# Down products with the activated tiles as the stationary operand

**Profiler page.** How to read it: one execution, slowest core, us unless ns; L and a number is a source line. 1 busy time by engine, 2 the same in 40 slices (tenths; PEclk the granted TensorE clock), 3 DMA queues, 4 the chain that set the end, 5 groups by cost and what they waited for, 6 DMA issues and landing times.

```text
span 1179.1 us, 26199 instructions
## 1 busy us (share of the span) xinstructions
PE 1174.1 (100%) x10423; PEld 1050.0 (89%) x10423; DVE 873.3 (74%) x1336; ACT 635.8 (54%) x1107; POOL 46.1 (4%) x44
## 2 busy tenths in 40 slices
PE   9999999999999999999999999999999999999998
PEld 8899998998998889988899998888889888888887
DVE  8898787868778686786867769677696776865565
ACT  6657456464563645636455463654636545364565
POOL 7240000000000000000000000000000000000000
PEclk9999999999999999999999999999999999999999
DMA  7311030110202002020020300203002030100001
GB/s 233 100 51 56 3 78 1 39 42 5 75 1 61 19 8 73 1 69 11 9 71 1 76 5 11 69 1 79 1 14 66 2 79 1 21 26 2 14 1 28
DMA packets 80273, 44.29 MB, mean 38 GB/s; under 512 B 54708, under 2 KB 70962, under 8 KB 80048
## 3 DMA queue, kind: packets, MB, share of 16 engines
q1 hardware_dynamic: 80032, 42.62, 14.1%
q10 hardware_dynamic: 144, 0.20, 0.0%
HBM read 30.99 MB, written 11.80 MB: 36 GB/s over the span
## 4 chain that ended last, share of the span: by engine, by line
PE 99%; DMA 0%; SPq 0%; DVE 0%; ACT 0%; issue 0%
PE up_pair L1154 37%; PE acc L1173 25%; PE up_pair L1161 18%; PE acc L1180 17%; DMA window<-in_x_dram 0%; PE acc L1154 0%; PE acc L1466 0%; PE acc L1467 0%; PE acc L1459 0%; PE acc L1460 0%; PE acc L1461 0%; PE acc L1546 0%; PE acc L1161 0%; PE up_pair L1590 0%; PE up_pair L1546 0%; DVE out_rows L829 0%
## 5 line engine op out<-in xcount | busy, mean ns | idle before, releaser
L1154 PE MATMUL up_pair<-in_hi,up_hi 64*128 64x512 f32 x1268 | 351.1, 387 | 0.0
L1154 PE MATMUL up_pair<-in_hi,up_lo 64*128 64x512 f32 x1272 | 351.0, 386 | 0.0
L1154 PE MATMUL up_pair<-in_lo,up_hi 64*128 64x512 f32 x1268 | 350.4, 386 | 0.0
L1173 PE MATMUL acc<-hid_lo,dn_hi 64*128 64x512 f32 x874 | 337.5, 386 | 0.0
L1173 PE MATMUL acc<-hid_hi,dn_hi 64*128 64x512 f32 x874 | 337.5, 386 | 0.0
L1180 PE MATMUL acc<-hid_lo,dn_tail 64*128 64x512 f32 x874 | 337.5, 386 | 0.0
L1173 PE MATMUL acc<-hid_hi,dn_lo 64*128 64x512 f32 x874 | 337.5, 386 | 0.0
L1180 PE MATMUL acc<-hid_hi,dn_tail 64*128 64x512 f32 x874 | 337.4, 386 | 0.0
L953 DVE SCALAR_TENSOR_TENSOR hidden<-hidden,up_pair 128x512 f32<-128x512 f32 x251 | 172.4, 687 | 185.6 <-ACT hidden L632 185.5
L958 DVE TENSOR_TENSOR hid_lo<-hidden,hid_hi 128x512 fp32r<-128x512 f32 x439 | 306.4, 698 | 2.0 <-ACT hid_hi L639 1.5
L632 ACT ACTIVATE hidden<-up_pair,half_col 128x512 f32<-128x512 f32 x251 | 172.9, 689 | 208.9 <-DVE hid_lo L958 146.8
(11 more groups left out here) (190 smaller groups left out, 1424.2 us busy)
## 6 DMA issues: line engine op xcount, KB each, us to landing
window<-in_x_dram SPq DMA_DIRECT2D x24, 288.0 KB
window<-in_x_dram SPq DMA_DIRECT2D x16, 384.0 KB, 4.3
out_dram<-out_rows SPq DMA_DIRECT2D x360, 16.0 KB, 1.5
turned_dram<-in_turned SPq DMA_DIRECT2D x56, 96.0 KB, 3.9
out_main<-turned_dram SPq DMA_DIRECT2D x14, 256.0 KB, 2.8
in_tail<-turned_dram SPq DMA_DIRECT2D x28, 128.0 KB, 3.0
stage<-in_moe_w_out_dram SPq DMA_DIRECT2D x7, 384.0 KB, 3.4
taps<-in_weight_gen_dram SPq DMA_DIRECT2D x1, 1344.0 KB, 6.2
```

Of the source, the lines that this page charges most:

```text
L1154: return nc.tensor.matmul(dst[:, :], w[lane[half], col:col + P], a[lane[half], :], start=first and product == 0, stop=False)
L1173: return nc.tensor.matmul(sums_of(i, n)[0], w[lane[half], k, :], a[lane[half], n % RING, :], start=half == LOW and product == 0 and k == 0 ...
```

**Timings so far.**

| what | value |
|---|---|
| time, median of 3 | 1180.81 us (1180.63 to 1181.18) |
| profiled execution | 1180.89 us, span 1179.1 us |
| PE busy | 1174.1 us (100%), 10423 products |
| PEld busy | 1050.0 us (89%), 10423 loads |
| DVE busy | 873.3 us (74%) |
| ACT busy | 635.8 us (54%) |
| POOL busy | 46.1 us (4%) |
| granted TensorE clock | 1.0 of full speed over the span |

**Task.**

```python
def _attn_ref(x, weight_gen):            # x (2, 4096, 192), weight_gen (2, 4096, 8, 7)
    w = softmax(weight_gen, axis=-1)     # 7 taps for each of 8 heads
    # causal window of 7 rows: out[b,s,h,g] = sum_k w[b,s,h,k] * x_pad[b,s+k,h,g]
    ...

def _moe_ref(x, w_gate, w_val, w_out):   # 192 -> 1536 -> 192
    g = x @ w_gate
    silu = g * (1.0 / (1.0 + np.exp(-g)))
    val = x @ w_val
    return (silu * val @ w_out).astype(np.float32)

def _moe2_ref(x, w_in, w_out):           # 192 -> 2048 -> 192
    h = x @ w_in
    relu6 = np.clip(h + 3.0, 0.0, 6.0)
    g = h * relu6 / 6.0
    return (g @ w_out).astype(np.float32)

def reference(**kwargs):
    x = _attn_ref(...).reshape(B * S, D)     # 8192 tokens, D = 192
    return _moe2_ref(_moe_ref(x, ...), ...)
```

**Modification.** The activated tile (128 hidden features by 128 tokens) becomes the stationary operand, and the down weights, 192 output features wide, stream. The sums have tokens on partitions: four groups of 128 tokens, two to a bank. The output is copied to `out_rows` by ScalarE and stored in one transfer. The sums of layer 1 are turned in squares by VectorE and go through DRAM to become `mid_main` and `mid_tail`. `period`'s calls are the same up to names. The diff, cut to its core:

```diff
-        dn_hi = {1: sb("dn1_hi", [P, N1, P], F32R), 2: sb("dn2_hi", [P, N2, P], F32R)}
-        dn_lo = {1: sb("dn1_lo", [P, N1, P], F32R), 2: sb("dn2_lo", [P, N2, P], F32R)}
-        dn_tail = {1: sb("dn1_tail", [P, N1, P], F32R), 2: sb("dn2_tail", [P, N2, P], F32R)}
+        dn = {1: sb("dn1", [P, N1, 2 * D], F32R), 2: sb("dn2", [P, N2, 2 * D], F32R)}
...
+            def bring_mid(b):
+                by_feature = mid_dram.rearrange("(e f) (t c) -> f e t c", f=SQ, c=P)
+                for t in range(STEPS):
+                    sp.dma_start(by_feature[:, :, t, :],
+                                 mid_turned[t * SQ:(t + 1) * SQ, :].rearrange("f (e c) -> f e c", c=P)
+                                 ).then_inc(s_mid_dram, 16)
+                sp.wait_ge(s_mid_dram, (b + 1) * STEPS * 16)
+                sp.dma_start(mid_main[:, :], mid_dram[0:P, :]).then_inc(s_mid_cols, 16)
+                for half in halves:
+                    sp.dma_start(mid_tail[half, :], mid_dram[P:D, :]).then_inc(s_mid_cols, 16)
...
+            def take_rows(b, bank):
+                if bank == 0:
+                    act.wait_ge(s_down, tile_no(b + 1, TILES - 1) + 1)
+                    wait(act, s_stored, b * STORES)
+                nc.scalar.copy(out_rows[:, bank * ROWS:(bank + 1) * ROWS], bank_sums(2, bank)).then_inc(s_out_rows, 1)
...
-            def sum_tail(b):
-            def fold_output(b):
-            def turn_output_main(b):
-            def turn_output_tail(b):
...
+            def turn_mid(b, bank):
+                if bank == 0:
+                    dve.wait_ge(s_down, tile_no(b, N1 - 1) + 1)
+                nc.vector.transpose(
+                    mid_turned[:, :].rearrange("p (e b q) -> p e b q", b=P // SQ, q=SQ)[:, :, 2 * bank:2 * bank + 2, :],
+                    bank_sums(1, bank).rearrange("p (b e q) -> p e b q", b=2, q=SQ)).then_inc(s_mid_turned, 1)
...
-            def down_main(half, i, n, product):
-            def down_tail(half, i, n, product):
...
+            def sums_of(i, n, c):
+                pair = acc_pair[1 if n < N1 or i == BLOCKS else 2]
+                return pair[:, c // 2, c % 2 * D:(c % 2 + 1) * D]
+
+            def down(rows, i, n, c, product, opens=False, closes=False):
+                y, k, tiles = layer_tile(n)
+                tokens = (hid_hi, hid_hi, hid_lo)[product][rows, n % RING, c * P:(c + 1) * P]
+                part = slice(D, 2 * D) if product == 1 else slice(0, D)
+                return nc.tensor.matmul(sums_of(i, n, c), tokens, dn[y][rows, k, part],
+                                        start=opens and k == 0 and c % 2 == 0 and product == 0,
+                                        stop=closes and k == tiles - 1 and c % 2 == 1 and product == 2)
+
+            def down_half(i, n, low_bank):
+                for c in range(2):
+                    for product in range(3):
+                        down(lane[LOW], i, n, 2 * low_bank + c, product, low_bank == 0, low_bank == 1)
+                        mm = down(lane[HIGH], i, n, 2 - 2 * low_bank + c, product, low_bank == 0, low_bank == 1)
+                return mm
...
             def gated_step(i, n, p, di, d):
                 at = number[i, "gated", n]
                 up_begin(at)
                 may_finish_downs()
-                down_tail(LOW, di, p, 0)
-                down_main(HIGH, di, p, 0)
-                down_tail(LOW, di, p, 1)
-                down_main(HIGH, di, p, 1)
+                finish_down(di, p)
                 pe.wait_ge(s_halves, at + 1)
                 tail_weights_ready(i, n)
...
+                for k in range(6):
+                    low_up(at, k)
+                    high_up(at, k)
...
                 may_begin_down(di, d)
-                down_main(LOW, di, d, 0)
-                high_up(at, 5)
-                down_main(LOW, di, d, 1)
-                down_tail(HIGH, di, d, 0)
-                down_main(LOW, di, d, 2)
-                down_tail(HIGH, di, d, 1).then_inc(s_down_half, 1)
+                begin_down(di, d).then_inc(s_down_half, 1)
...
-            def last_downs(i):
...
-            def transpose_last():
...
```

More of the change, by code:

```diff
@@ L178, in swiglu_hardswish_kernel @@
         turned_dram = nc.dram_tensor("turned_dram", (D, COLS), F32, kind="Internal").ap()
-        last_tail = mid_tail
+        mid_dram = nc.dram_tensor("mid_dram", (D, COLS), F32, kind="Internal").ap()
         piece_buf = stage + [mid_main, mid_tail, swapped]
@@ L248, in swiglu_hardswish_kernel @@
         s_in2_hi = sem("s_in2_hi")
-        s_swapped = sem("s_swapped")
-        s_out_other = sem("s_out_other")
+        s_out_rows = sem("s_out_rows")
         s_near_rows = sem("s_near_rows")
         s_far_rows = sem("s_far_rows")
[L253 to L260, removed]
+        s_last_rows = sem("s_last_rows")
+        s_mid_dram = sem("s_mid_dram")
+        s_mid_cols = sem("s_mid_cols")
         s_half = sem("s_half")
@@ L409, in store_last, with bank_sums @@
                           ).then_inc(s_stored, 16)
+        def bank_sums(y, bank):
+            return acc_pair[y][:, bank, 0:ROWS]
         block = ctx.enter_context(nc.Block())
@@ L481, in bring_input @@
                     sp.dma_start(in_tail[half, :], turned_dram[P:D, :]).then_inc(s_in_cols, 16)
-            def store(b):
[L485 to L494, removed]
+            def bring_mid(b):
[8 more added lines that the diff above has]
+                    sp.dma_start(mid_tail[half, :], mid_dram[P:D, :]).then_inc(s_mid_cols, 16)
+            def store(b):
+                sp.dma_start(out_by_p[:, steps_of(b) * D:(steps_of(b) + STEPS) * D], out_rows[:, :]
+                             ).then_inc(s_stored, 16)
             load_window0()
@@ L510, in _ @@
             load_window(2)
-            for q in range(PIECES1 + STAGES, PIECES):
+            MID_AT = PIECES1 + STAGES
+            for q in range(PIECES1 + STAGES, MID_AT):
+                load_piece(q)
+            sp.wait_ge(s_mid_turned, 2)
+            sp.wait_ge(s_w_lo, OWN)
+            bring_mid(0)
+            for q in range(MID_AT, PIECES):
                 load_piece(q)
@@ L516, in _ @@
             bring_input(2)
+            sp.wait_ge(s_mid_turned, 4)
+            sp.wait_ge(s_in2_lo, 2)
+            bring_mid(1)
             for i in range(2, BLOCKS - 2):
-                sp.wait_ge(s_out_turned, 2 * i - 2)
+                sp.wait_ge(s_out_rows, 2 * i - 2)
                 store(i - 2)
                 sp.wait_ge(s_conv, i * CONV_OPS + LAST_PRODUCT)
-                sp.wait_ge(s_stored, i * STORES - STORES)
                 if steps_of(i + 2) == 0:
@@ L527, in _ @@
                 bring_input(i + 1)
-            sp.wait_ge(s_out_turned, 2 * BLOCKS - 6)
+                sp.wait_ge(s_mid_turned, 2 * i + 2)
+                sp.wait_ge(s_in2_lo, 2 * i)
+                bring_mid(i)
+            sp.wait_ge(s_out_rows, 2 * BLOCKS - 6)
             store(BLOCKS - 4)
@@ L532, in _ @@
             bring_input(BLOCKS - 1)
[L533 to L536, removed]
+            for b in range(BLOCKS - 2, BLOCKS):
+                if b == BLOCKS - 1:
+                    sp.wait_ge(s_out_rows, 2 * b - 2)
+                    store(b - 2)
+                sp.wait_ge(s_mid_turned, 2 * b + 2)
+                sp.wait_ge(s_in2_lo, 2 * b)
+                bring_mid(b)
+            sp.wait_ge(s_out_rows, 2 * BLOCKS - 2)
+            store(BLOCKS - 2)
             sp.wait_ge(s_near_rows, 1)
@@ L585, in _ @@
                     k = slice(at, at + CHUNK)
[L586 to L589, removed]
+                    last = nc.gpsimd.tensor_tensor(dn[y][:, k, D:], raw, as_f32(dn[y][:, k, 0:D]), ALU.subtract)
                 last.then_inc(s_w_lo, 1)
@@ L610, in weight_hi @@
                     k = slice(at, at + CHUNK)
-                    nc.scalar.copy(dn_hi[y][:, k, :], raw[:, :, 0:P])
-                    last = nc.scalar.copy(dn_tail[y][:, k, 0:TAIL], raw[:, :, P:D])
+                    last = nc.scalar.copy(dn[y][:, k, 0:D], raw)
                 last.then_inc(s_w_hi, 1)
@@ L710, in period @@
                         nc.scalar.activation(warm[:, i + 1:i + 2], half_col[:, :], ACT.Exp)
-                    if n == 0 and has_in2:
-                        act.wait_ge(s_mid, i)
+                    at_in2 = 6 if fixed(i, 1) else 0
+                    if n == at_in2 and has_in2:
+                        act.wait_ge(s_mid_cols, i * BROUGHT)
                         nc.scalar.copy(inp[2]["hi"][:, :], mid_main[:, :]).then_inc(s_in2_hi, 1)
-                    if n == 1 and has_in2:
+                    if n == at_in2 + 1 and has_in2:
                         nc.scalar.copy(inp[2]["tail_hi"][:, :], mid_tail[:, :]).then_inc(s_in2_hi, 1)
-                    if n == LAG and has_out:
-                        take_sum2(i - 2)
+                    if n in (LAG, LAG + 1) and has_out:
+                        take_rows(i - 2, n - LAG)
                     if n == N1 + 10 and has_next and not fixed(i, 0):
@@ L721, in period @@
```

(198 more changed lines are left out.)

158 lines of the change are left out of this document (18 added, 140 removed).

**Predicted.** TensorE was taken to bound the kernel. Twelve load-paced slots per down tile gave +132 us at 119 ns or +67 at 107 ns over 448 tiles; it took 1300 us, range 1165 to 1330.

**After the run.** The kernel now needs 8.5% more time.

| what | before | after |
|---|---|---|
| time, median | 1180.72 us (1180.52 to 1181.18, 6 runs) | 1281.3 us (1280.53 to 1282.74, 6 runs) |
| ratio | | 1.0852, 95% interval 1.0838 to 1.0866 |
| profiled span | 1179.1 us | 1279.8 us |
| products and loads on TensorE | 10423 each | 16596 each |
| DVE / ACT busy | 873.3 / 635.8 us | 853.2 / 609.3 us |

The kernel became slower by 100.6 us. First the page of the kernel after, its parts on busy time and on the chain of waits; they answer to the earlier trace rows.

A forecast was written before the change was run, and what follows sets the result against it.

The forecast's parts named there:

- TensorE alone bounds the kernel: Whole kernel: TensorE holds 99% of the chain that ended last; no wait on another engine is of any size.
- Its main way: Down products: each brings its own weight load, so slots don't fall below about 107 to 119 ns; slower 0.70.
- The 107 ns: Down products: lower figure for the time of one 192-column product on its row half, giving +67 us.
- The term that was mis-sized: Down products: time of one product on its row half, 119 ns, twelve per tile, 1.43 us.
- The sum of +132 us: Down tiles: twelve products of 119 ns per row half, 0.295 us more per tile, times 448 tiles.
- both bounds: Whole kernel: added time of +67 us at 107 ns per down product and +132 us at 119 ns.
- the end would save 1 us: End of the kernel: its simpler form after the change saves 1 us.
- Its other way: Down products: loads hide behind 192 columns, 92 to 93 ns each, time 1170 us; faster had 0.27.
- the detour of mid through memory: Between layers: two hops of 3 to 4 us, period some 70 us; only the last block may show a few us.
- short streams of this type run at a lower rate: Down products: short products may run slower than any profile row shows, a heavy tail above; no separate size or chance.

**Why the prediction was right, and by how much its size was off.**

The main cause: with the activated tile as the stationary operand, each down product of 192 columns needs its own load of 128 weight columns, and that load, not the stream, sets the distance of two products of one row half (a slot). It is 111.6 ns, where 192 columns are 80 ns at the granted 2.4 GHz. A down tile has 12 such slots on each row half and costs 1.34 us; before it had 5 slots of 227 ns, 1.135 us. Times 448 tiles that is 92 of the 100.6 us. The rest is about 10 us at the changes between down and up products, less 1 us that the end saves. The change saved a tenth of the columns, but it cut them into streams that are shorter than the load that each of them brings.

How it is shown: with the stream cut to 128 columns the kernel took 1282.6 us, no less than the 1281.3 us of the change. With loads of 64 columns instead of 128, as many products and the same stream, it took 1175.0 us. With the same columns in 8 loads per tile instead of 12 it took 1188.9 us. With the stream widened to 256 columns, the slot grew to 120.0 ns only and the time to 1324.4 us. The loads beside the products say the same: with 128 and 192 columns they start 111 to 112 ns apart, 50 and 21 ns behind the start of a product, and with 256 columns 2 ns behind it.

Point by point:

- The prediction said that TensorE alone bounds the kernel, before and after: right. Its products are busy 1273.9 of 1279.8 us, and it waited 0.7 us for others after the first 12 us.
- Its main way was that a load takes longer than the 80 ns of its columns and becomes the pace, at 107 to 119 ns: right, and the measured 111.6 ns lies between. The argument for it was weaker than its result. It took 30 ns for 64 weight columns from the loads of transposes (108 and 138 ns) and added the 46 ns by which the loads of this kernel are longer. Loads of this kernel's own kind record 132 ns for 64 columns and 187 for 128, so 64 columns cost 55 ns and 128 about 110. That the sum came near 100 ns was luck in part. The 107 ns had no row behind it. That the next load starts with the current product holds only where the stream paces (2 to 3 ns behind); among the down products here it starts 21 ns behind.
- The term that was mis-sized is the slot. The sum of +132 us took 119 ns for it, the distance of 256-column products, which the prediction held to be as well a load's pace. Those are paced by their own columns, at 119 to 120 ns, and the bare load is 7 to 8 ns below: 7.4 ns times 5376 slots are 40 us too much. The 1300 us named was a point between both bounds; the time came out at 1281.3.
- What the sum left out: the changes between down and up products, some 620 of each kind. By the starts of the products, the runs of up products are 23 us longer in all than slots of 227 ns make them, and the runs of down products 13 us shorter than slots of 111.6 ns. Both hold the early record of load-paced products, so only the net of 10 us is a cost. With the 92 us, and less 1 us at the end, this makes 101, against 100.7 us between the two profiled spans.
- That the end would save 1 us: right. From the start of the last down product to the end of the span it went from 4.3 to 3.2 us.
- Its other way was that the loads hide behind 192 columns, whose slot would then be 92 to 93 ns, and the time 1170 us, some 10 us below the kernel before. The changed kernel does not go that way. With half-width loads a slot is 88.7 ns and the kernel is 6 us faster than before, but the nearness to 10 us is luck: slots of 88.7 ns alone save 32 us, and the changes between down and up products, where the up products keep their wide loads, take 28 back. That run leaves half the tokens out of the sums, so it is no kernel one could use.
- That the detour of mid through memory hides: right, and of the few us that might have shown in the last block none did. Its two hops took 2 and 3 us in the median, and TensorE did not wait for it.
- The prediction left a chance that short streams of this type run at a lower rate: not seen. With half-width loads 192 columns took 88.7 ns, below the 92 to 93.

The Trainium skill, TensorE: Matmul & The Clock Gate, section "LDWEIGHTS (loading the stationary operand)", says that a load takes, in ns, the number of its weight columns divided by 1.2, whatever the number of rows. By that rule, as an estimate, 128 columns take 107 ns and 64 take 53, so the load would pace 192 columns and a half load would not. The traces agree: loads of 128 columns set a pace of 111.6 ns with 128 rows and of 112 ns with 64, within 5 ns of the rule, and with the half load the slot fell to the 88.7 ns of its 192 columns. The recorded duration of one load is longer than the rule, 184 to 192 ns for 128 columns and 132 for 64, and is not the pace.

**What to carry to other kernels.**

Count loads beside columns before operands are swapped: a product costs the longer of its stream and its load, here about 112 ns for 128 fp32r weight columns. So, as an estimate, a stream shorter than about 240 columns saves nothing: (111.6 - 13) * 2.4 is 237, with the 13 ns that a 256-column product of 120.0 ns takes over its columns. If tokens must come out on partitions, stream everything that the same stationary tile meets in one product; 384 columns per load, in place of two loads for 192 each, brought back 92 of 100 us here. That run added two groups of tokens into one place; a kernel with right sums needs a place of 384 columns for each group, one to a bank of 512, and an addition behind, and no run here has that. It would also only come near the kernel before, not below it. A busy TensorE at full clock with a busy load lane (89% before, 90% after) says nothing of which of the two paces it: compare the distance of starts with the columns at the clock, and see whether a load starts with its product (stream-paced, 2 to 3 ns behind it here) or later (load-paced, 21 to 50 ns).

**What was not expected of the hardware.**

- The pace is 111.6 ns at 128 and at 192 columns and 120.0 ns at 256: the step from load-paced to stream-paced lies between 192 and 256.
- Loads for all 128 rows overlap the running product on the same rows: at the end of the kernel with streams of 256 columns, products follow each other at 120 ns, although each has a load of about 112 ns. The loads of both row halves also run side by side without slowing: 112 ns apart on each of two 64-row halves, as on 128 rows.
- The rest of a load shows in the record of the next long product: the first 512-column product took 414 ns after 192-column ones, 442 after 128-column ones, and 393 after 256-column ones, against 387 in the kernel before. After 192-column products with half-width loads it took 414 too, as its own load has the full 128 columns.
